# Linear attention and two MLPs: pairs of heads run beside the first MLP, against all pairs first with two in flight and then both MLPs in tiles of 512

### Which function is being tuned?

```python
for t in range(S):                      # attention, per batch and head
    state = alpha[:, :, t, :, None] * state + np.einsum('bhd,bhe->bhde', k[:, :, t], v[:, :, t])
    y[:, :, t] = np.einsum('bhd,bhde->bhe', q[:, :, t], state)
x = y.transpose(0, 2, 1, 3).reshape(B * S, H * D)
h = x @ w_in                            # first MLP
x = (np.maximum(h, 0.0) + moe_alpha * np.minimum(h, 0.0)) @ w_out
a, b = x @ w1, x @ w2                   # second MLP
out = (a * b @ w3) @ w_out2
```

### What was edited?

Three blocks become one. All 16 pairs come first, in 17 rounds of six steps: round a runs scores 0 to 5 of pair a and, between them, the rest of pair a-1 (scores 6 and 7, scores times v, transposes, k*v, states, q*state). The two pairs have their own k, q, products, score tiles and two PSUM banks each. The w3*w_out2 product is spread over two groups a round (steps 2 and 5). The last round holds two h blocks of the first MLP. Then both MLPs run as one sequence over tiles of 512 tokens, with the multiplication of h two steps ahead of its use; weights are loaded and split in slices, some of them during the rounds, the second MLP's during the last tile of the first. The score slots of one pair no longer alternate between two sets of banks, so a score waits for the mask of the score before it.

```diff
-TOK = SEQ // 2
+TOK = 512
+RING = 4
+STAGES = 3
+EARLY = 4
+SKEW = 6
+ROUNDS = PAIRS + 1
+def fold_slots():
+    at = {}
+    for r in range(1, ROUNDS - 1):
+        at[r, 2] = 2
+        at[r, 5] = 3 if r <= 4 else 2
     return at
...
+                def score(p, k):
+                    r, pp, l = p % 2, p // 2, k - 1
+                    if k == 0:
+                        pe.wait_ge(s_in, 32 * (p + 1))
+                        if due(p - 1):
+                            pe.wait_ge(s_kt, 2 * (p - 1))
+                            pe.wait_ge(s_st, (NC - 1) * (p - 1))
+                    elif k == 1:
+                        pe.wait_ge(s_mask[r], MASKED * pp + 1)
+                        pe.wait_ge(s_q0, p + 1)
+                    else:
+                        pe.wait_ge(s_mask[r], MASKED * pp + k)
+                        pe.wait_ge(s_qu[r], LEVELS * pp + l)
+                        pe.wait_ge(s_ku[r], LEVELS * pp + l)
+                        pe.wait_ge(s_kr[r], LEVELS * pp + l)
...
             @block.tensor
...
+                for a in range(ROUNDS):
+                    p, q = of_round(a)
+                    for j in range(SKEW):
+                        if p is not None:
+                            score(p, j)
+                        if q is not None:
+                            if j == 0:
+                                score(q, 6)
+                                score_v(q, 0)
+                            elif j == 1:
+                                score(q, 7)
+                                for k in (1, 2, 3):
+                                    score_v(q, k)
+                            elif j == 2:
+                                k_transpose(q)
+                                fold(a, j)
+                                k_v(q)
+                                score_v(q, 4)
+                            elif j == 3:
+                                score_v(q, 5)
+                            elif j == 4:
+                                for k in (6, 7):
+                                    score_v(q, k)
+                            else:
+                                q_state(q)
+                                fold(a, j)
+                        if p is None and j in (2, 4):
+                            h_block(j // 2 - 1)
+
+                for n in range(2, N + 2):
+                    if n < N1:
+                        h_block(n)
+                    elif n < N:
+                        ab_block(n)
+                    if n - 2 < N1:
+                        acc_block(n - 2)
+                    else:
+                        out_block(n - 2)
...
             @block.vector
...
+                q_first(0)
+                for a in range(ROUNDS):
+                    p, q = of_round(a)
+                    for j in range(SKEW):
+                        if p is not None:
+                            if j >= 1:
+                                q_update(p, j - 1)
+                            if p == 1 and j == 0:
+                                dve.wait_ge(s_pool_zero, 2)
+                            mask(p, j)
+                        if q is not None:
+                            if j == 0:
+                                q_update(q, 5)
+                                mask(q, 6)
+                            elif j == 1:
+                                q_update(q, 6)
+                            elif j == 3:
+                                states(q)
+                        for m in folded_in(a, j):
+                            wp_low(m)
...
+                        if j == 5 and a + 1 < PAIRS:
+                            q_first(a + 1)
...
             @block.gpsimd
...
+                for a in range(ROUNDS):
+                    p, q = of_round(a)
+                    for j in range(SKEW):
+                        if p is not None:
+                            k_update(p, j)
+                            if 1 <= j <= 3:
+                                product(p, j + 1)
+                            if j == 4:
+                                product(p, 5)
+                                product(p, 6)
+                            if j == 5 and p + 1 < PAIRS:
+                                product(p + 1, 0)
+                                product(p + 1, 1)
+                        if q is not None and j == 0:
+                            k_update(q, 6)
+                for n in range(N):
+                    low(n)
```

More of the change, by code:

```diff
@@ L42 @@
 SETS = 1 + LEVELS
-PIECES = SCORES + 3
+SLOT = NC2 * HALF
 DM = NH * HD
@@ L47, with fold_begin, folded_in, build @@
 F1, F2 = FF1 // P, FF2 // P
-TOK = SEQ // 2
+TOK = 512
+SUB = TOK // P
 TILES = NB * SEQ // TOK
[L50 to L68, removed]
-    return at
[L74 to L79, removed]
+N1 = TILES * F1
+N2 = TILES * F2
+N = N1 + N2
+SLICE = 2 * DM
+RING = 4
[3 more added lines that the diff above has]
+ROUNDS = PAIRS + 1
+SBUF_BASE = 16512
+def fold_slots():
[3 more added lines that the diff above has]
+        at[r, 5] = 3 if r <= 4 else 2
+    return at
+FOLD = fold_slots()
+assert sum(FOLD.values()) == F2 * F2
+def fold_begin(r, j):
+    return sum(n for at, n in FOLD.items() if at < (r, j))
+def folded_in(r, j):
+    before = (r, j - 1) if j else (r - 1, SKEW - 1)
+    first = fold_begin(*before)
+    return [m for m in range(F2) if first < F2 * (m + 1) <= first + FOLD.get(before, 0)]
+EARLY_AT = {8: ("x", 0), 9: ("x", 1), 10: ("x", 2), 11: ("w", 0), 12: ("w", 1), 13: ("w", 2), 14: ("w", 3)}
+SLICE_LOAD_AT = {7: 0, 8: 1, 9: 2, 12: 3}
+def build(nc, qka, vset, vnat, masks, identity, alpha, wbc, w3t, w_out2, out):
+    xs = nc.dram_tensor("attention_out", [DM, NB * SEQ], F32, kind="Internal")
     x2s = nc.dram_tensor("first_mlp_out", [TILES, P, DK * TOK], F32, kind="Internal")
@@ L107, in build @@
[L107 to L118, removed]
@@ L131, in build @@
[L131 to L135, removed]
+        KB = 1024
+        wp_hi = at("wp_hi", 0, [P, F2, DM], F32R)
+        wp_lo = at("wp_lo", 12 * KB, [P, F2, DM], F32R)
+        W_HI, W_LO = 24 * KB, 72 * KB
+        wb_hi = at("wb_hi", W_HI, [P, F1, SLICE], F32R)
+        wb_lo = at("wb_lo", W_LO, [P, F1, SLICE], F32R)
+        X0 = 120 * KB
@@ new lines, in build @@
+        STAGE = X0 + 18 * KB
+        w_stage = [at(f"w_stage{n}", STAGE + 3 * KB * n, [P, SLICE]) for n in range(STAGES)]
+        SMALL = STAGE + 9 * KB
+        alpha_sb = at("alpha_sb", SMALL, [P, F1])
+        ident = at("ident", SMALL + 64, [P, P])
+        masks_sb = at("masks_sb", SMALL + 576, [P, LEVELS - 1, HALF], U8)
+        MISC = SMALL + KB
+        SET = [W_HI + 4 * 3 * KB, W_LO + 4 * 3 * KB]
+        MASKED_COLS = 2 * (2 + MASKED - 1) * SLOT
+        kw = [[at(f"k{n}_set{r}", SET[r] + 3 * KB * n, [P, SEQ]) for n in range(2)] for r in range(2)]
@@ new lines, in build @@
+        state = at("states", MISC + 9 * KB + 4544, [P, NC - 1, HD])
+        ys = at("y_sb", MISC + 9 * KB + 5504, [P, SEQ])
+        W2 = MISC + 9 * KB + 8576
+        w_out2_sb = at("w_out2_sb", W2, [P, F2, DM])
+        w3_sb = [at(f"w3_sb{r}", W2 + 12 * KB + 4 * KB * r, [P, F2, P]) for r in range(2)]
+        G = W2 + 20 * KB
+        X1 = MISC
+        x_raw = [at(f"x_raw{r}", o, [P, DK, TOK]) for r, o in enumerate((X0, X1))]
+        x_hi = [at(f"x_hi{r}", o + 6 * KB, [P, DK, TOK], F32R) for r, o in enumerate((X0, X1))]
@@ new lines, in build, with t_bank @@
+        out_sb = [at(f"out_sb{r}", W_HI + 3 * KB * F2 + 6 * KB * r, [P, SUB, DM]) for r in range(2)]
+        y_bank = bank[0:2]
+        wp_bank = bank[2:4]
+        h_bank = bank[2:4]
+        acc_bank = [sc[0][:, 0, :], sc[0][:, 1, :], sc[1][:, 0, :]]
+        a_bank = [sc[1][:, 1, :], bank[1]]
+        b_bank = [bank[0], bank[2]]
+        out_bank = acc_bank + [bank[3]]
+        T_FIRST = 4
+        def t_bank(r, c):
+            return sc[r][:, c // T_FIRST, ROWS * (c % T_FIRST):ROWS * (c % T_FIRST + 1)]
@@ L150, in build @@
+        s_mask = [sem(f"scores_masked{r}") for r in range(2)]
         s_scopy = sem("last_scores_copied")
@@ L158, in build @@
         s_yo = sem("y_stored")
-        s_w = [sem(f"wb_loaded{r}") for r in range(2)]
-        s_whi = sem("wb_hi_written")
-        s_wlo = sem("wb_lo_written")
         s_w2 = sem("w_out2_loaded")
@@ L167, in build @@
         s_wplo = sem("w3_w_out_lo_written")
-        s_x = [sem("x_first_rows_loaded"), sem("x_last_rows_loaded")]
+        s_w = [sem(f"w_slice_loaded{n}") for n in range(STAGES)]
+        s_whi = sem("w_slice_hi_written")
+        s_wlo = sem("w_slice_lo_written")
+        s_x = [sem(f"x_loaded{r}") for r in range(2)]
         s_xhi = sem("x_hi_written")
@@ L223, in score_sides @@
             return [(0, 0, 0, 0), (1, 0, 1, 1)] if k == 0 else [(0, k - 1, 0, 1)]
[L225 to L248, removed]
@@ L265, in attention_sp_store @@
[L265 to L278, removed]
@@ L705, in _, with qka_load @@
             def _(sp):
+                def qka_load(p):
+                    r, pp = (p - 1) % 2, (p - 1) // 2
```

(176 more changed lines are left out.)

1089 lines of the change are left out of this document (378 added, 711 removed).

### Where does the old version spend its time?

One profiled execution on the slowest core, in us unless ns is written; L12 is line 12 of the kernel. 1 busy time (PEld: TensorE's weight loads), 2 busy tenths in 40 slices (PEclk: granted clock), 3 DMA queues, 4 the chain that ended last, 5 costly groups with the idle time before them and its releaser, 6 DMA issues. The chain is left out here.

```text
span 1028.2 us, 27479 instructions
## 1 busy us (share of the span) xinstructions
PE 967.2 (94%) x11792; PEld 874.3 (85%) x11792; DVE 456.0 (44%) x796; ACT 281.4 (27%) x585; POOL 319.1 (31%) x363
## 2 busy tenths in 40 slices
PE   3887969999999999999999999998999999999998
PEld 2544558888888888898898899998999999999997
DVE  2555545555546546546546544442432222222221
ACT  1333322232222222222222221212332222322322
POOL 4324415545545545545545523232000000000000
PEclk9899979999999999999999999999999999999999
DMA  7656532422422422422422232010110110110000
GB/s 255 181 161 161 166 115 55 111 93 42 118 86 50 130 79 51 123 79 57 129 70 60 89 98 91 2 45 15 56 47 1 47 47 1 47 47 1 24 24 24
DMA packets 25816, 79.08 MB, mean 77 GB/s; under 512 B 3296, under 2 KB 12640, under 8 KB 21984
## 3 DMA queue, kind: packets, MB, share of 16 engines
q1 hardware_dynamic: 25696, 77.32, 25.8%
HBM read 62.56 MB, written 14.16 MB: 75 GB/s over the span
## 5 line engine op out<-in xcount | busy, mean ns | idle before, releaser
L831 POOL TENSOR_TENSOR g_lo<-g,g_hi 128x384 fp32r<-128x384 f32 x128 | 142.7, 1119 | 176.8 <-ACT g_hi L859 176.8
L811 DVE TENSOR_SCALAR g<-bank,alpha_sb 128x384 f32<-128x384 f32 x128 | 79.1, 618 | 197.2 <-PE bank L684 194.5
L859 ACT CAST g_hi<-g 128x384 fp32r<-128x384 f32 x128 | 65.8, 514 | 349.3 <-DVE g L813 349.3
L461 POOL TENSOR_TENSOR wc_raw<-wc_raw,even_x_raw 128x384 f32<-128x384 f32 x96 | 102.7, 1069 | 141.9 <-PE score_banks L322 115.5
L682 PE MATMUL bank<-x_hi,wb_hi 128*128 128x384 f32 x384 | 137.6, 358 | 7.4 <-DVE x_lo L801 4.6
L684 PE MATMUL bank<-x_hi,wb_lo 128*128 128x384 f32 x384 | 129.9, 338 | 0.0
L683 PE MATMUL bank<-x_lo,wb_hi 128*128 128x384 f32 x384 | 129.6, 338 | 0.0
L996 DVE TENSOR_TENSOR ab<-a_sb,bank 128x384 f32<-128x384 f32 x64 | 35.6, 556 | 174.7 <-ACT a_sb L1041 174.7
L682 PE MATMUL more_score_banks<-g_hi,wb_hi 128*128 128x384 f32 x256 | 94.0, 367 | 1.0
L469 ACT COPY wc_raw<-wc_raw 128x384 f32<-128x384 f32 x112 | 64.6, 576 | 80.0 <-PE score_banks L322 47.5
L683 PE MATMUL more_score_banks<-g_lo,wb_hi 128*128 128x384 f32 x256 | 86.0, 336 | 0.0
(11 more groups left out here) (93 smaller groups left out, 1914.8 us busy)
## 6 DMA issues: line engine op xcount, KB each, us to landing
wc_raw<-v_sets SPq DMA_DIRECT2D x16, 1152.0 KB, 5.4
wc_raw<-qka SPq DMA_DIRECT2D x32, 432.0 KB, 6.2
wb_stage<-wb SPq DMA_DIRECT2D x24, 256.0 KB, 4.5
v_rows_sb<-v_rows SPq DMA_DIRECT2D x16, 288.0 KB, 3.4
attention_out<-y_sb SPq DMA_DIRECT2D x32, 144.0 KB, 2.3
first_mlp_out<-x_out SPq DMA_DIRECT2D x8, 576.0 KB, 4.7
w_sb<-w3t SPq DMA_DIRECT2D x8, 512.0 KB, 8.2
out<-out_sb SPq DMA_DIRECT2D x7, 576.0 KB, 3.4
```

The source lines that it names most:

```text
L461: pool.tensor_tensor(dst, src, f.unsqueeze(3).to_broadcast(list(src.shape)), ALU.mult)\
L811: dve.tensor_scalar(t, h, 0.0, alpha_sb[:, f:f + 1], ALU.min, ALU.mult).then_inc(s_neg, 1)
L831: pool.tensor_tensor(g_lo[f % G_RING][:, :], g[f % 2][:, :], g_hi[f % G_RING][:, :].bitcast(F32), ALU.subtract).then_inc(s_glo, 1)
L859: act.copy(g_hi[f % G_RING][:, :], g[f % 2][:, :]).then_inc(s_ghi, 1)
```

### How long did it take before?

| | us |
|---|---|
| median of 3 executions | 1028.03 |
| lowest, highest | 1026.8, 1029.23 |
| profiled execution, its own time | 1030.08 |
| its span in the profile | 1028.2 |
| TensorE matmul busy | 967.2 (94%) |
| TensorE weight load busy | 874.3 (85%) |
| VectorE busy | 456.0 (44%) |
| GpSimd busy | 319.1 (31%) |
| ScalarE busy | 281.4 (27%) |
| DMA moved | 79.08 MB, mean 77 GB/s |

### What was predicted before the run?

TensorE was taken to bound the kernel before. MLPs of 698 us plus 349 us for rounds, start and end, less two early h blocks, gave 1047 us; some 10 us off for fixed matmul overhead gave 1037 us, range 995 to 1075.

### What happened to the run time?

The kernel now needs 4.4% more time.

| | before | changed |
|---|---|---|
| median | 1027.76 us | 1073.76 us |
| lowest to highest | 1026.8 to 1029.23 | 1067.93 to 1078.92 |
| span of the profiled execution | 1028.2 | 1065.9 |
| mean granted clock of TensorE | 0.983 | 0.957 |

The changed kernel takes 1.0445 times as long (95% interval 1.0383 to 1.0507): 46 us slower. The forecast was 1037 us, slower, with a range of 995 to 1075. The profiled execution of the changed kernel is the fastest of its four (1067.93 us), so its span lies 6 us nearer to the kernel before than the median does.

A forecast was written before the change was run, and what follows sets the result against it.

The forecast's parts named there:

- last correction: On the MLP matmuls: their overhead may be partly fixed per matmul, giving some 10 us, from 1047 to 1037 us.
- The MLPs at the same price per column: Both MLPs: 2592 matmuls of 512 columns at 231 ns instead of 3456 of 384 at 173 ns, staying at 698 us.
- The round: One pair round: 18.5 us walked plus 2 us of issue stalls, 20.5 us; fifteen full rounds are 308 us.
- walk: Within a round: q update 0.74 us, mask 0.58 us, two hand-overs, states and the other pair's updates, to 18.5 us.
- The strongest way to be wrong: Rounds of 18.5 us with issue stalls hidden and 512-column matmuls at 227 ns: about 1007 us; faster was given 0.37.

The follow-up runs named there:

- run 6: Not a follow-up run: in "fp32r passes with a weight load each run 6 to 7% above both", run is a verb and 6 belongs to the percentage.

### Why was the prediction right, and where its sizes were off?

The direction was right and the size was not: 9 us slower were forecast and 46 came. That the range of 995 to 1075 us held has luck in it, since 1073.8 us lies 1 us inside and two of the four executions (1076.7 and 1078.9) lie outside. The 37 us between forecast and median are 10 us of a last correction, 21 us of fifteen rounds at 21.9 instead of 20.5 us, and 6 us between the profiled execution and the median.

**The cause of the outcome.** The 12 pairs that ran between the MLP's matmuls cost 14.1 us each there; in a round of its own a pair costs 21.9 us, of which some 3 us are w3*w_out2 products. The four pairs of the old first block had been as dear, some 23 us each by an estimate (145.5 us less 44 for 64 products of 0.69 us and 10 for the first load). All pairs and the product went from 315 us to 360 us, and the rest from 713 to 706 us. With all pairs first but one in flight and tiles of 384 the kernel took 1172.8 us, 144 us more than before; two pairs in flight gave back 83 to 87 us, tiles of 512 gave back 12 to 16.

What makes a pair dear in a round is that TensorE waits and nothing fills the wait. Over the kernel it waits 50 us under "issue", taken here for instructions (24 us before), and 41 us for masks (4 us before). It spends 92 us at 1.2 GHz against 35 us before (mean clock 0.957 and 0.983), which costs at most 46 us against 17. By an estimate from these sums a round of 21.9 us is 3 us of products, 6 of waits, up to 3 of half clock, and about 10 of the pair's own matmuls; the matmuls themselves did not become dearer than beside the MLP, where a pair took 14.1 us with TensorE 98% busy at a clock of 0.99. Data traffic has a small part in the difference: with the pairs' loads left out of both kernels they are still 39 us apart (1036.8 and 998.2).

**The MLPs at the same price per column: right.** 512 columns were priced at 231 ns from the 173 ns of 384; measured were 230 ns, and 696 us for all MLP matmuls against 698. The Trainium skill, "TensorE: Matmul & The Clock Gate", Back-to-back issue gap, gives N/2.4 + 2.5 ns for the gap of an isolated matmul, 162.5 ns at 384 columns and 216 at 512; this case's fp32r passes with a weight load each run 6 to 7% above both. For a stream of weight loads and matmuls the same section gives some 131 ns at 512 columns, and with 230 ns this trace does not agree. The last correction, 10 us off because part of the overhead might be fixed for each matmul, was the wrong way to mend the sum: the pace gave 2 us. With it left out the forecast was 1047 us.

**What the tile size gives: not in the sum.** With tiles of 384 in the changed order the kernel took 1089.6 us, 16 more. The pace is only 4 us of that. Some 5 us more are lost in the first tile, where VectorE splits weights before each g and TensorE waits for g (82 instead of 115 matmuls in 20 us); the rest was not traced. It is no saving of 16 us against the kernel before, whose first tiles were filled with pairs: all that is not pairs or product became 7 us shorter.

**The round: 20.5 us forecast, 21.9 measured.** Its 20.5 us were a walk through TensorE's and VectorE's steps, 18.5 us without issue waits, and 2 us for these. Without the pairs' loads a round took 19.65 us, with 22.2 us of issue waits left in the kernel, or 1.5 us a round; leaving the loads out took 2.3 us from a round. The reading that issue waits would come back in each round was right: 50.2 us in all, 3 us a round. What the walk took for the pace, VectorE's q update and mask between two scores, was not the pace alone: halving the masks left the time where it was (1072.5 against 1073.8 us), with 14 us less of mask waits and 16 us more of issue waits. Placing the products between more steps took 16 us of mask waits away and 12 us off the time, so these waits are a part of the round too.

**The clock: missing from the sum.** The forecast priced all small matmuls at the full clock. In the changed kernel they run at half clock for several microseconds behind a long wait: q*state 2.39 instead of 1.30 us behind a wait of 4.04 us. The three rounds from 74 to 150 us took 24 to 28 us at a mean clock of 0.75, the nine later ones 20 us at 0.90. The clock is not all of it: the first full round took 27.0 us at 1.00, with 6 us of issue waits. In the kernel before it is the same: without the pairs' loads its first block was 25 us shorter, issue waits there fell from 18.5 to 3 us, and its clock rose from 0.92 to 0.99. The Trainium skill's page "TensorE: Matmul & The Clock Gate", HAM oscillation, describes the same pattern, a matmul kernel that is throttled anew behind each wait for data; the trace agrees, with a granted clock of 0.96 before and 0.50 behind the wait of 4.04 us.

**The strongest way to be wrong** was that issue stalls hide behind the two pairs' waits and that 512 columns pay a fixed overhead (227 ns), 1007 us. The first did not happen (50 us of issue waits), the second hardly (230 ns).

**What stays open.** Issue waits more than halve (50 to 22 us) when q, k, alpha, v sets and v rows are not loaded, and instructions come through the same DMA engines, one packet among 192 of data around a wait of 4.04 us. But leaving the v sets out alone, half of the bytes, took only 4 us off, and loading them in four pieces nothing (1074.0 us). Which of the other loads delays the instructions was not run. Nor was another possible cause of the 41 us of mask waits: before, the scores of one pair alternated between two sets of banks, and changed, each score waits for the mask of the score before it.

No version that computes everything beat the kernel before. The best of the changed order, with the products spread over four steps, took 1061.8 us, and 1058.7 with the v sets in pieces.

### What carries over to other kernels?

In this kernel small dependent matmuls were cheapest between long independent ones: the same pair cost 14.1 us beside an MLP and some 19 us (21.9 with its products) in a software pipeline of two pairs. When such work is moved to a stage of its own, price each wait of TensorE twice, once for its length and once for the half clock behind it, and read from the first stage what the trace calls issue. A shorter chain on another engine may be worth nothing where the engine it feeds has other waits close behind: masks of half the width gave nothing here, while other work laid into the waits for masks gave 12 us.

### What was not expected of the hardware?

- The waits under "issue" did not go with the amount of data moved: 50.2 us of issue waits with all loads, 51.7 without the v sets (half of the bytes), 22.2 without all of the pair loads.
- The Trainium skill, "Runtime: NRT & Kernel Launch", Instruction fetch mechanics, holds the crossing of a 16 KiB block of instructions to be mostly hidden. Here, if the waits under "issue" are fetches (inferred), the trace does not agree: single waits last up to 4.8 us, and leaving out the pairs' loads, with which these waits fell, was worth 37 us (1073.8 to 1036.8) in the changed kernel and 31 us (1029.0 to 998.2) in the kernel before.
- TensorE's clock fell with waits of any releaser: with one pair in flight it was 0.894, with 134.9 us of mask waits, none over 2.2 us, and only 17.5 us of issue waits. Doubling the product's work (45 us more) left it at 0.957.
